# Two more buffers in the hidden layers of a slot-routed expert block, and another order of four small products on TensorE

### What does this kernel compute?

```python
# soft mixture: x is 3072 x 384, phi 384 x 32, w1 8 x 384 x 1024, w2 8 x 1024 x 384
logits = x @ phi
d = softmax over tokens of logits;  slot_input = d.T @ x
for e in range(8):
    h = np.maximum(slot_input[e] @ w1[e], 0.0)
    slot_out[e] = h @ w2[e]
c = softmax over slots of logits
x = c @ slot_out
# routed mixture: the skip score and the router's logits are x @ w_skip and x @ w_gate;
# each token that is computed uses the expert with the largest logit
```

### What does the change do?

The turned hidden rows and the slot outputs of experts 4 to 7 get buffers of their own, placed where later buffers of the routed mixture lie. On VectorE the copies of the second four's hidden rows go ahead of the reductions to `rad`, on ScalarE `high_of_c(3)` goes ahead of `take_so(0)`. On TensorE `combine_by_slot(3)` moves ahead of `hidden_by_column(1)`, both products of the first four's slot outputs move behind `second_layer(1)`, the last combine group becomes one piece behind the router's product, and two calls `keep_warm(2)` go away.

```diff
+    h_at = spot[0]
     h_hi = [sb(f"h_hi{i}", [P, GN], F32R) for i in range(HB)]
...
+    spot[0] = h_at
+    h1t_of = [h1t, sb("h1t_1", [P, FT, P])]
+    so_of = [so, sb("so_1", [P, DM])]
...
                     if G:
-                        dve.wait_ge(so_done, G)
-                    dve.tensor_copy(h1t[:, k * FH:(k + 1) * FH, :].rearrange("p t m -> p (t m)"), h1t_bank(G, k)).then_inc(h1t_ready, 1)
+                        dve.wait_ge(h1_done, NG)
+                    dve.tensor_copy(h1t_of[G][:, k * FH:(k + 1) * FH, :].rearrange("p t m -> p (t m)"), h1t_bank(G, k)).then_inc(h1t_ready, 1)
...
             dve.wait_ge(dev_step, 3)
+            take_h1t(1)
             link(dve.tensor_reduce(rad[:], dev2[:], AX, ALU.add))
...
             link(dve.tensor_reduce(lo_lane[:], lane_halves[:], AX, ALU.add))
-            take_h1t(1)
...
                 act.wait_ge(so_done, G + 1)
-                if G:
-                    act.wait_ge(sos_done, G)
-                act.activation(so[:], bank[2][:, 0:DM], ACT.Copy).then_inc(so_ready, 1)
+                act.activation(so_of[G][:], bank[2][:, 0:DM], ACT.Copy).then_inc(so_ready, 1)
...
             high_of_c(2)
+            high_of_c(3)
             take_so(0)
-            high_of_c(3)
...
             combine_by_slot(2)
+            combine_by_slot(3)
             hidden_by_column(1)
             second_layer(0)
             pe.wait_ge(rad_ready, 1)
             pe.transpose(rad_ps, rad_top[:], ident[:]).then_inc(rad_done, 1)
-            combine_by_slot(3)
-            pe.wait_ge(sel_set, 3)
-            out_by_channel(0)
-            out_by_slot(0)
             combine_by_slot(4)
             second_layer(1)
             pe.wait_ge(rad_ready, 2)
             pe.matmul(reach_ps, reach_row[:], ones_row[:, 0:1], start=True, stop=True).then_inc(rad_done, 1)
-            combine_by_slot(5, range(2))
-            keep_warm(2)
+            pe.wait_ge(sel_set, 3)
+            out_by_channel(0)
             out_by_channel(1)
-            combine_by_slot(5, range(2, GT))
+            out_by_slot(0)
             pe.wait_ge(wr_in, 32)
             pe.wait_ge(mean_ready, 1)
...
             last.then_inc(sog_done, 1)
-            keep_warm(2)
+            combine_by_slot(5)
             pe.wait_ge(so4_ready, 2)
```

More of the change, by code:

```diff
@@ L214, in build @@
     assert spot[0] <= a_end, (spot[0], a_end)
+    spot[0] = h_at
+    h1t_of = [h1t, sb("h1t_1", [P, FT, P])]
+    so_of = [so, sb("so_1", [P, DM])]
+    assert spot[0] <= a_end
     spot[0] = room_end
@@ L1613, in second_layer @@
                             pe.wait_ge(w2_in[g], 16)
-                        last = pe.matmul(bank[2][SLOTS * g:SLOTS * (g + 1), 0:DM], h1t[:, t, SLOTS * g:SLOTS * (g + 1)], w2_of[G * GE + g][:, t, :],
+                        last = pe.matmul(bank[2][SLOTS * g:SLOTS * (g + 1), 0:DM], h1t_of[G][:, t, SLOTS * g:SLOTS * (g + 1)], w2_of[G * GE + g][:, t, :],
                                          start=(t == 0), stop=(t == FT - 1), skip_group_check=True)
@@ L1621, in out_by_channel @@
                     s0, s1 = G * GE * SPE, (G + 1) * GE * SPE
-                    last = pe.matmul(so_t_ps[:, k, s0:s1], so[:, k * P:(k + 1) * P], sel_of[:, G, 0, s0:s1], start=True, stop=True,
+                    last = pe.matmul(so_t_ps[:, k, s0:s1], so_of[G][:, k * P:(k + 1) * P], sel_of[:, G, 0, s0:s1], start=True, stop=True,
                                      skip_group_check=True)
@@ L1626, in out_by_slot @@
             def out_by_slot(G):
-                pe.matmul(bank[3][:, 0:DM], sel_of[:, G].rearrange("p r s -> p (r s)"), so[:], start=(G == 0), stop=(G == NG - 1),
+                pe.matmul(bank[3][:, 0:DM], sel_of[:, G].rearrange("p r s -> p (r s)"), so_of[G][:], start=(G == 0), stop=(G == NG - 1),
                           skip_group_check=True).then_inc(sos_done, 1)
```

### What did one profiled run look like?

The page is one execution under the profiler, slowest core; times in us unless marked ns, Lnnn a source line. Parts: engine busy times, 40 slices in busy tenths (PEclk is TensorE's granted clock), DMA queues, the critical chain, the costliest instruction groups (busy, mean ns, idle before and its releaser), DMA issues.

```text
span 206.2 us, 6655 instructions
## 1 busy us (share of the span) xinstructions
PE 193.9 (94%) x2593; PEld 144.6 (70%) x2594; DVE 154.6 (75%) x376; ACT 63.1 (31%) x144; POOL 80.2 (39%) x132
## 2 busy tenths in 40 slices
PE   6999899999999999999999999999899999999980
PEld 6988677787888888877887776433445575548980
DVE  2889999979987987888799764388547056757991
ACT  0311222222313232222222255124303047467520
POOL 2178944444654555555333040037602000401330
PEclk9999999999999999999999999999999999999998
DMA  5999967888989786878986999999930028600996
GB/s 142 282 266 273 324 184 242 247 274 212 319 214 293 219 280 206 259 240 280 292 263 211 392 431 399 424 418 436 423 129 3 0 93 287 235 0 7 361 341 218
DMA packets 22737, 52.17 MB, mean 253 GB/s; under 512 B 4656, under 2 KB 14384, under 8 KB 21680
## 3 DMA queue, kind: packets, MB, share of 16 engines
q1 hardware_dynamic: 19248, 46.47, 66.7%
q10 hardware_dynamic: 3456, 5.25, 8.9%
HBM read 46.99 MB, written 4.72 MB: 251 GB/s over the span
## 4 chain that ended last, share of the span: by engine, by line
PE 75%; DVE 10%; DMA 5%; issue 5%; ACT 2%; SPq 1%; DVEq 0%; ACTq 0%
PE ps L1444 11%; PE ps L1386 11%; PE ps L1467 6%; PE ps L1406 6%; PE ps L1595 5%; PE ps L1614 5%; PE ps L1475 4%; PE ps L1456 4%; PE ps L1420 4%; DMA wx<-w2b 3%; PE ps L1485 2%; DMA w1e<-w1b 2%; PE ps L1532 2%; DVE x L1066 2%; PE ps L1783 2%
## 5 line engine op out<-in xcount | busy, mean ns | idle before, releaser
L643 POOL TENSOR_TENSOR kt<-raw,dec_k 128x512 f32<-128x512 f32 x23 | 35.1, 1528 | 37.6 <-PE ps L1386 25.2
L1151 ACT ACTIVATE xt<-ps 128x384 f32<-128x384 f32 x24 | 11.7, 490 | 61.7 <-PE ps L1475 43.8
L828 DVE TENSOR_TENSOR at<-ps,mask 128x1024 f32<-128x1024 f32 x24 | 29.2, 1216 | 1.5 <-PE ps L1386 1.5
L1386 PE MATMUL ps<-rt,kt 48*128 48x128 f32 x384 | 27.9, 285 | 0.1
L635 POOL TENSOR_TENSOR ks<-kn,dec_n 128x384 f32<-128x384 f32 x20 | 22.4, 1120 | 13.9 <-PE ps L1456 13.6
L1386 PEld LDWEIGHTS ps<-rt,kt 48*128 48x128 f32 x384 | 23.3, 187 | 4.2 <-issue 3.6
L1444 PE MATMUL ps<-at,vn 128*64 128x128 f32 x384 | 26.3, 279 | 0.0
L1444 PEld LDWEIGHTS ps<-at,vn 128*64 128x64 f32 x384 | 20.5, 136 | 4.7 <-issue 4.5
L809 DVE TENSOR_TENSOR rt<-raw,dec_r 128x512 f32<-128x512 f32 x24 | 19.6, 817 | 0.6 <-DMA raw<-rT 0.4
L1144 ACT ACTIVATE yt<-ps 128x512 f32<-128x512 f32 x24 | 14.3, 597 | 15.8 <-PE ps L1444 15.8
L831 DVE TENSOR_TENSOR rk<-raw 128x512 f32<-128x512 f32 x24 | 18.9, 789 | 0.3 <-PE ps L1420 0.3
(11 more groups left out here) (255 smaller groups left out, 327.3 us busy)
## 6 DMA issues: line engine op xcount, KB each, us to landing
w_first<-w1a SPq DMA_DIRECT2D x8, 768.0 KB, 6.8
w_first<-w2a SPq DMA_DIRECT2D x8, 768.0 KB, 6.4
a_slot<-w1a SPq DMA_DIRECT2D x4, 1536.0 KB, 14.8
x_slot<-w2a SPq DMA_DIRECT2D x3, 1536.0 KB, 13.2
out<-x SPq DMA_DIRECT2D x11, 384.0 KB, 3.5
kn<-k_nat SPq DMA_DIRECT2D x20, 192.0 KB, 5.1
vn<-v_nat SPq DMA_DIRECT2D x20, 192.0 KB, 5.7
raw<-kT ACTq DMA_DIRECT2D x20, 96.0 KB, 3.1
```

What stands on the lines that cost most here:

```text
L643: pool.tensor_tensor(kt[b % 2][:], k_raw[b], dec_k[:], ALU.mult).then_inc(kt_ready, 1)
L828: dve.tensor_tensor(at[i][:], scores.rearrange("p (h c) -> p h c", c=C), bcast(mask[:], 1, H), ALU.mult).then_inc(at_ready, 1)
L1386: last = pe.matmul(scores[:, (h * PAIRS + q) * C:(h * PAIRS + q + 1) * C], kt[i][rows, q, :], rt[i][rows, q, :], start=True, stop=True, sk ...
```

### How long did it take before?

| | |
|---|---|
| time, median of 3 runs | 209.48 us (208.74 to 213.83) |
| profiled execution, its own time | 208.09 us |
| its span in the profile | 206.2 us |
| TensorE matmul busy | 193.9 us (94%), 2593 instructions |
| VectorE busy | 154.6 us (75%) |
| ScalarE busy | 63.1 us (31%) |
| GpSimd busy | 80.2 us (39%) |
| chain that ended last | PE 75%, DVE 10%, DMA 5%, issue 5%, ACT 2% |
| granted TensorE clock, 141 to 198.5 us | 1.00 |

### Faster or slower?

Faster: a run takes 1.1% less time than it did.

| | before | after |
|---|---|---|
| time, median of 18 runs | 210.11 us | 208.91 us |
| ratio after / before | | 0.9885, 95% interval 0.9845 to 0.9924 |
| profiled execution, its own time | 208.09 us | 205.56 us |
| its span | 206.2 us | 203.8 us |
| TensorE matmul busy | 193.9 us | 193.0 us |

The change makes the kernel 1.15% faster, 2.4 us: within 2%, and clear of the noise. The ratio compares only the runs in the faster of the two states that executions of a kernel fall into, while the medians in the table, which lie 1.2 us apart, are over all 18 runs. On the 209.48 us of the first series that is 207.1 us.

What follows compares the result with a forecast made beforehand. The prediction took TensorE to bound the kernel around the change. Saving 2.1 us at the last four's layer and losing 0.1 behind it brings the guess 2.0 us sooner, nearly all reaching the end: 207.3 us, range 206.0 to 208.7.

Steps and rivals of the forecast that it cites:

- the main mechanism: Around the last four's second layer: a combine group and the first four's two products, 0.81 and 0.74 us, leave the path ahead.
- The last four's layer starts at about 155.95 us and saves 2.1 us: Last four's second layer, before at 158.04 us: waits only for bank 2, emptied at 155.90 us; saves 2.1 us.
- Behind the layer 2.2 us instead of 2.13, a loss of 0.1: From the last four's layer to the guess: products replace half a combine group and idle matmuls; about 2.2 us, 0.1 lost.
- Later work only shifts, nearly all of the 2.0 us should reach the end: Behind the guess: TensorE only trades idle matmuls for a whole combine group; nearly all of 2.0 us reaches the end.
- Both weight loads move with it, the second 6.97 us long: Routed expert's two weight loads behind the guess: both come sooner with the guess, 2.0 us; the second takes 6.97 us.
- The path runs through the loads: Path to the end: last four's layer, slot outputs by channel, mean, guess, two weight loads, then the routed expert.
- The way to the slower side, half the clock without the idle matmuls: Layer to guess: TensorE's clock halves, 7.4 us double, giving 214.5 us; chance of slower by over 2% 0.03.

### Why was the prediction right, and where its steps missed?

The kernel got faster by 1.15% (ratio 0.9885, interval 0.9845 to 0.9924), 2.4 us on a span of 206.2; forecast were 2.2 us, 209.48 to 207.3. The direction and the main mechanism were right. That the sizes agree so well is in part luck.

**The main cause, shown for 1.6 us:** between the first four's second layer and the guess of the first routed expert, TensorE covered its waits (for ScalarE's copies of the slot outputs and for the mean) with combine groups and idle matmuls, while the first four's two products stood there as work of their own. Now these products cover the waits. One combine group fills a wait for the ReLU copies (0.8 us, now 0.4), another runs behind the router's product where idle matmuls stood, and the idle matmuls are gone. That stretch fell from 10.11 to 8.51 us. The whole gain takes both the new order and the second buffer for the hidden rows. With the two products put back ahead of the last four's layer, and all else of the change kept, the guess came 1.37 us later, and TensorE waited 0.8 us for copies of the slot outputs and 0.4 us for the mean (time 0.995 of the kernel before, interval 0.984 to 1.006). With one buffer for the turned hidden rows it came 0.86 us later, after a wait of 0.9 us for VectorE's copies (0.997, interval 0.984 to 1.010). Taking the idle matmuls out of the kernel before, alone, gave nothing at the end (0.9995, interval 0.9869 to 1.0121). There the part of the span from the start of the first four's second layer on, called the tail, was 56.24 us against 56.15. With the routed expert's loads freed from the guess in both kernels, the change still took 1.62 us off the tail.

**"The last four's layer starts at about 155.95 us and saves 2.1 us": right.** It started at 155.91 and, counted from the first four's layer, 2.04 us sooner. The copies of the hidden rows, from 155.51 us on before, ran at 150.00 us, 5.5 us sooner where the prediction had some 4. What the layer waited for last was another than foreseen: bank 2 was empty at 155.81 us, and TensorE's combine group ended at 155.90.

**"Behind the layer 2.2 us instead of 2.13, a loss of 0.1": mis-sized.** It was 163.77 - 161.28 = 2.49 us, a loss of 0.36. The terms that the prediction names, 0.3 for the reach product, twice 0.6 to 0.8 and 0.74, add up to between 2.24 and 2.64; it took the low end. The products by channel of both fours took 1.44 us, and the product by slot, 0.74 us, outlasts the wait for the mean that it fills. With that product behind the guess the guess came 0.30 us sooner. So the guess gained 1.6 us and not 2.0.

**"Later work only shifts, nearly all of the 2.0 us should reach the end": right for what the guess gained.** With the loads free in both kernels 1.62 us at the guess became 1.62 us at the end.

**"Both weight loads move with it, the second 6.97 us long": moved, but not as long.** In the profiled executions another 0.69 us was gained between the first router matmul and the end of the routed expert's linear part, because TensorE no longer waited 0.2 and 0.4 us for that expert's weights. The sooner guess doesn't explain this: the loads of `wx` were issued about 1.8 us sooner, and TensorE's router products began 1.79 us sooner. The second of these loads took 6.2 us in this one execution. The same load took 6.97 us in the kernel before and up to 8.65 in others, and no run shows that the change shortens it. The two differences, -0.4 from the sum behind the layer and +0.7 from the loads, nearly cancel, which is luck. The prediction's own sum, 2.1 less 0.1, also gives 2.0 us and not the 2.2 that it forecast, and its price for half the clock, 7.4 us on 207.3, gives 214.7 and not 214.5.

**"The path runs through the loads": half right.** The chain of waits of the kernel before does go through them. But with both loads freed from the guess its tail fell only from 56.15 to 55.65 us, and by 0.92 us up to TensorE's last matmul; the changed kernel's tail did not fall at all (53.84 and 54.03 us). TensorE's sequence carries the gain, and the loads add what sticks out beyond it.

The tails account for 1.6 us, and the interval of the measured ratio for 1.6 to 3.3. Whether more than 1.6 us comes from the change is open.

**The way to the slower side, half the clock without the idle matmuls, did not come in the profiled execution:** the granted clock was 1.00, the higher level of 2.4 GHz, in every stretch from 149.96 to 195.94 us. Nine of the changed kernel's 18 runs had a mean granted clock of 0.970 to 0.988, but the kernel before had such runs too (0.969 to 0.997 in seven runs on one chip). The risk lies near: when the product by slot was moved behind the guess, the 0.4 us wait for the mean stood open again, the clock was granted at 0.68 and then 0.50 (1.2 GHz) for about 4 us, and the tail grew by 1.54 us although the guess was sooner. With one buffer for the hidden rows TensorE was busy for 1.14 of 2.00 us and 0.85 of 1.90 us while it waited for weights, and the clock fell to 0.87 and 0.50. The Trainium skill, in "TensorE: Matmul & The Clock Gate", section "HAM oscillation — how this bites in real kernels", describes a kernel in which waits for a transfer bring the clock down, so that the work behind each wait starts cold; the trace with one buffer agrees, 0.50 behind 1.9 us of waits, though its waits were shorter, 1.0 us at most, than the 3 to 5 us of the kernel described there.

### What carries over to other kernels?

A chain of waits that runs through a transfer says that the transfer ended last, not what it costs: read how long the bound engine waited for it (0.6 us here, beside loads of 4.15 and 6.97 us), for a sooner transfer gives about that much. Freeing these loads gave 0.92 us up to TensorE's last matmul and 0.50 at the end. When such a wait is gone after a change, compare how long the transfer itself took: here it was 0.7 us shorter, and no run shows that the change made it so. When products move, count the waits that they fill or leave open at both places, as well as their own time: here the same two products, ahead of the guess in both orders, made 1.37 us of difference. Idle matmuls in an engine's sequence can mark waits that real work can take; removing them alone gave nothing here.

### What did the runs show of the hardware that was not expected?

The same load of 768 KB, the second one of `wx`, took 6.97 us in the chain before and 6.2 us in the changed kernel, 7.12 us in the kernel before without idle matmuls, and 8.33, 8.65 and 8.2 us in the changed kernel with the products ahead, with one buffer, and with the product by slot behind the guess. Its issue stands at the same place of the program each time; why its length differs is open.

The granted clock fell behind waits that were short: to 0.68 and 0.50 behind one of 0.4 us for the mean, in a kernel that was busy for all but 0.44 us of the 2.2 us ahead of 166.60. In the profile of the changed kernel, which fills that wait, it stayed at 1.00. The kernel with the open wait had a mean clock of 0.968 to 0.984 in all four of its runs, but the changed kernel also had runs with 0.970 to 0.988 beside those with 0.991 to 0.999. Whether this one wait brings the fall was not settled.
